# Block-diagonal states and a rearranged opening in a chunked linear-attention and two-MoE kernel

## The chip, the core and the metric

The kernel runs on one NeuronCore of a Trainium2 chip. The metric is the device time of one launch in microseconds; lower is better. TensorE (PE) does the matrix products, VectorE (DVE), ScalarE (ACT) and GpSimd (POOL) the element work, SyncE (SP) issues most DMAs. The profile shows TensorE's granted clock as a share of full speed: 1.0 is 2.4 GHz, 0.5 is 1.2 GHz.

## The reference

```python
def _attn_ref(r, k, v, w, u):            # B, H, S, D = 4, 8, 768, 48
    state = zeros((B, H, D, D))
    for t in range(S):
        kt, vt, rt = k[:, :, t], v[:, :, t], r[:, :, t]
        cur = einsum('bhd,bhe->bhde', u[None] * kt, vt)
        y[:, :, t] = einsum('bhd,bhde->bhe', rt, state + cur)
        state = w[None, :, :, None] * state + einsum('bhd,bhe->bhde', kt, vt)

# x = y as (B*S, H*D) = (3072, 384); then two layers 384 -> 2048 -> 384
h = x @ w_in;  g = max(h, 0) + alpha * min(h, 0);  x = g @ w_out
h = x @ w_in2; g = h * tanh(softplus(h));          x = g @ w_out2
```

## The kernel before

The 3072 tokens are 24 chunks of 128; six chunks are one sequence. A chunk has two units (`v = 2c + x`), each of two head pairs. The two heads of a pair lie in partition rows 0 to 47 and 64 to 111. The scores inside a chunk are made by halving levels (`score`, L1058: 104 small matmul records per unit, into the banks `hid`, `lev` or `acc`), copied into `scores` by ScalarE (`copy_high`, L862) and VectorE (`pick_scores`, L611), and multiplied by v in `attend` (L1084 to L1105). What earlier chunks leave comes from the state.

`state` holds per pair a block of 112 rows and 48 columns: head 0's 48x48 matrix over head 1's. `attend` multiplies it for each head `q` by `r_state` (L1097), which GpSimd has written in two versions per pair, each zero in the other head's rows (`rows_for_state`, L459, with the table `power_split`); the scores' product of the same head (L1103) is added in the same PSUM place. A matmul is given a part of the array by its places: `places[q]` are output partitions 0 to 47 and 64 to 111, so both L1097 and L1103 use one half of the array's columns for each head. In the profile an fp32 matmul is two records, each with its own weight load.

`sum_state` (L1045, L1054) makes a chunk's own sum of k times v, and VectorE's `advance_state` (L590) decays the state and adds that sum, in four instructions of 112x48; `ends_sequence` chunks get a memset (L586) in its place.

The first ten units (`first_tile`, chunks 0 to 4) run before the first matmul of the MoE layers. There TensorE does per unit `score`, in even units `sum_state`, in units 2 to 8 a filler `warm` (L996, a full-array product of the identity), and then `attend` of the unit before. VectorE scales keys (L319), picks scores, advances the state; GpSimd scales queries (L309), makes `r_state` (L459), `k_state` (L486) and `ruk` (L472, L476). Then come six tiles of 16 steps of layer 1 (`up` L1022 into `hid`, VectorE's and ScalarE's activation, `down` L1038 two steps later), in which the remaining units are interleaved at places fixed by `unit_at`, `attended_at` and `chunk_summed_at`. Layer 2 follows without attention.

Before `first_tile` VectorE clears eight buffers and builds tables of powers of w (L572 to L577), SyncE loads decay, the token rows of r and k, bonus, the feature rows of r and k, v, weights and slope in the order of its code, GpSimd clears `rk_rows` and builds `ident` and ten mask parts (L438). Each engine runs its own list in order and meets the others at semaphores.

Of the kernel before, what the change touches and what calls it, by code (L numbers as in the profile page):

```python
# [36 lines left out]
P = 128  # L37
# [46 lines left out]
def build(nc, rk_t, rkv, decay, bonus, slope, weights, out):  # L84
# [4 lines left out]
    with ctx:  # L89
# [20 lines left out]
        sizes = (k_size, q_size, 8 * CHUNK, 2 * PAIRS * P, 4 * PAIRS * CHUNK, 6 * FEATURES)  # L110
# [6 lines left out]
        r_state = r_state.rearrange("p (x h a t) -> p x h a t", x=2, h=2, a=2)  # L117
# [15 lines left out]
        power_split = sb("power_split", [P, 2, PAIRS, CHUNK])  # L133
# [34 lines left out]
        s_small = sem("s_small")  # L168
# [4 lines left out]
        tables_in = sem("tables_in")  # L173
        s_ptok = sem("s_ptok")
# [102 lines left out]

        def token_bank(rep, c):

            return acc[0] if rep == 0 and c % 2 else tok  # L280
# [53 lines left out]
        def _(sp):  # L334
# [46 lines left out]
            load_rk(2)  # L381
            for c in range(2, CHUNKS_PER_TILE + 2):
                load_rows(c)
                load_rk(c + 1)
                if c > 2:
                    fill_holes(sp, c - 3)
                load_v(c)
            load_weights(3)
# [28 lines left out]
        def _(pool):  # L417
            nc.gpsimd.memset(rk_rows[:], 0.0).then_inc(zero_pool, 1)
# [5 lines left out]
            nc.gpsimd.memset(power_split[:], 0.0).then_inc(zero_pool, 1)  # L424
# [30 lines left out]
            def rows_for_state(c, par, x):  # L455
# [3 lines left out]
                nc.gpsimd.tensor_tensor(r_state[0:ROWS, x], spread(rk_rows[0:ROWS, par, 0, pairs], 1, 2),  # L459
                                        power_split[0:ROWS, :, pairs], ALU.mult).then_inc(rstate_done, 1)  # L460
# [7 lines left out]
            def products(c, par, uses):  # L468
# [5 lines left out]
                if isinstance(c, int) and c == 0:  # L474
                    pool.wait_ge(s_small, 32)
                nc.gpsimd.tensor_tensor(ruk[:], ruk[:], bonus_tok[:], ALU.mult).then_inc(s_ruk, 1)  # L476

            def scale_for_state(c, par, uses):
# [4 lines left out]
                if first_tile:  # L483
                    pool.wait_ge(s_ptok, 1)
                heads = k_state[:, par].rearrange("p a (h d) -> p (a h) d", h=2)[:, :, 0:D]
# [4 lines left out]
            def first_tile():  # L490

                scale_for_state(0, 0, 1)
                queries_of(0, 0, 1)
                products(1, 1, 1)
                pool.wait_ge(zero_act, 3)
# [40 lines left out]
            halve_masks(1)  # L536
# [21 lines left out]
        def _(dve):  # L558
            nc.vector.memset(w_pow[:], 0.0).then_inc(s_zero, 1)
            nc.vector.memset(state[:], 0.0).then_inc(s_zero, 1)  # L560
            for buf, value in ((half, 0.5), (shift, 0.5 * SEED_SCALE + SEED_SHIFT), (three_halves, 1.5),
                               (k_state, 0.0), (power, 1.0), (power_rev, 1.0), (tok, 0.0)):
# [18 lines left out]
            def advance_state(c, bank):  # L581

                now, new = state[0:ROWS, c % HELD], state[0:ROWS, (c + 1) % HELD]
                reached(dve, av_done, PER_CHUNK * (c - 1))
                if ends_sequence(c):
                    nc.vector.memset(new, 0.0).then_inc(state_done, 2)  # L586
# [43 lines left out]
            def first_tile():  # L630
# [29 lines left out]
                keys_of(0, 1)  # L660
                dve.wait_ge(s_masks, 2 * LOW + 2)
                for v in range(FIRST):
                    c, x = divmod(v, PER_CHUNK)
                    ends = c == CHUNKS_PER_TILE
                    if v == 0:
                        keys_of(1, 0)
                    if ends and x == 0:
                        x_lo_part(c - 1, 0, c - 1, token_bank(0, c - 1))
                    if x == 0:
                        advance_state(c, token_bank(0, c))  # L670
# [34 lines left out]
            def tile1(t):  # L705

                for j in range(STEPS):
# [3 lines left out]
                    if summing is not None:  # L711
                        advance_state(summing, tok)
# [502 lines left out]
```

## Time and profile before

| | us |
|---|---|
| median of 3 runs | 987.1 (986.12 to 987.58) |
| the profiled execution | 985.91 |
| its span | 984.1 |
| TensorE busy | 964.1 |
| VectorE busy | 668.6 |
| ScalarE busy | 619.4 |
| GpSimd busy | 372.5 |

The span is the time between the first and the last instruction of the profiled execution, whose own device time is 1.8 us more. Busy times of an engine are unions of its records. TensorE's records overlap each other, since a matmul's end is modelled; the step from one start to the next is what it holds the engine for.

### The profile page before, as it was taken

To read this page: it belongs to the slowest core of one execution; us is meant where nothing else is said; L and a number is where in the kernel's file an instruction comes from. 1 tells how busy PE (TensorE), PEld (TensorE's weight loads), DVE (VectorE), ACT (ScalarE), POOL (GpSimd) and SP (SyncE) were. 2 spreads that over 40 slices of the span, in tenths; PEclk is the share of its full clock that TensorE was granted. 3 is DMA by queue.
4 is the path that set the end of the run, shared out by engine and by line. 5 is a ranking of instruction groups with operands and counts; after the bars stand their busy time and mean duration, and the time that the engine had idled before them with its cause. 6 is when DMAs were issued, how large, how long until landed. Compare 5 with 4: busy or idle time off the path is not lost.

```text
span 984.1 us, 24022 instructions
## 1 busy us (share of the span) xinstructions
PE 964.1 (98%) x9504; PEld 785.6 (80%) x9504; DVE 668.6 (68%) x1405; ACT 619.4 (63%) x1274; POOL 372.5 (38%) x664
## 2 busy tenths in 40 slices
PE   6989999999999999999999999999999999999998
PEld 4668778888888888888888888888888888888886
DVE  7897776666666666656653437877777777677775
ACT  6656565445545454555535658878777777787775
POOL 8987687666666676666501430000000000000000
PEclk7799999999999999999999999999999999999999
DMA  6344322111211121111004330000001000000000
GB/s 186 91 134 132 111 62 79 49 49 58 88 46 46 56 84 46 45 46 62 15 8 162 97 128 33 33 1 33 33 33 33 1 32 0 16 16 0 33 1 32
DMA packets 22313, 54.35 MB, mean 55 GB/s; under 512 B 4928, under 2 KB 10432, under 8 KB 22208
## 3 DMA queue, kind: packets, MB, share of 16 engines
q1 hardware_dynamic: 20384, 43.43, 14.8%
q10 hardware_dynamic: 1824, 9.49, 2.4%
q8 instruction: 70, 1.15, 0.5%
q14 instruction: 35, 0.29, 0.1%
HBM read 41.10 MB, written 9.44 MB: 51 GB/s over the span
## 4 chain that ended last, share of the span: by engine, by line
PE 89%; POOL 6%; issue 2%; DMA 1%; DVE 0%; SPq 0%; ACT 0%; POOLq 0%; DVEq 0%; ACTq 0%
PE acc L1038 39%; PE hid L1022 28%; PE lev L1022 10%; PE lev L1080 7%; PE tok L1103 2%; POOL arena L309 2%; PE tok L1097 2%; POOL arena L319 1%; POOL arena L459 1%; PE tok L1054 1%; DMA arena<-rk_t 1%; PE acc L996 1%; POOL arena L486 0%; POOL w_lo L465 0%; POOL ruk L472 0%
## 5 line engine op out<-in xcount | busy, mean ns | idle before, releaser
L1022 PE MATMUL hid<-x_parts,w_hi 128*128 128x512 f32 x864 | 290.2, 390 | 1.6 <-DMA x_parts<-y 0.9
L1038 PE MATMUL acc<-g_hi,w_hi 128*128 128x512 f32 x576 | 231.2, 401 | 0.0
L1038 PE MATMUL acc<-g_hi,w_lo 128*128 128x512 f32 x576 | 225.1, 391 | 0.0
L1022 PEld LDWEIGHTS hid<-x_parts,w_hi 128*128 128x128 f32 x864 | 162.3, 188 | 37.2 <-issue 2.6
L611 DVE COPY_PREDICATED scores<-mask,lev 64x128 f32<-64x128 int8 x420 | 149.7, 356 | 28.8 <-ACT scores L862 17.1
L1022 PE MATMUL hid<-x_parts,w_lo 128*128 128x512 f32 x432 | 168.5, 390 | 0.0
L1038 PE MATMUL acc<-g_lo,w_hi 128*128 128x512 f32 x576 | 162.4, 390 | 0.0
L701 DVE SCALAR_TENSOR_TENSOR hid<-relu_neg,neg_slope,hid 128x512 f32<-128x512 f32 x96 | 72.5, 755 | 124.8 <-ACT hid L907 124.4
L906 ACT ACTIVATE relu_neg<-hid 128x512 f32<-128x512 f32 x96 | 57.3, 596 | 157.2 <-PE hid L1022 155.2
L1038 PEld LDWEIGHTS acc<-g_hi,w_hi 128*128 128x128 f32 x576 | 108.2, 188 | 23.6 <-issue 0.2
L1038 PEld LDWEIGHTS acc<-g_lo,w_hi 128*128 128x128 f32 x576 | 108.2, 188 | 22.9
L1038 PEld LDWEIGHTS acc<-g_hi,w_lo 128*128 128x128 f32 x576 | 108.3, 188 | 21.1
L309 POOL TENSOR_TENSOR arena<-arena,power 112x128 f32<-112x128 f32 x282 | 114.3, 438 | 19.7 <-DVE w_lo L695 19.7
L827 ACT ACTIVATE g_hi<-hid 128x512 fp32r<-128x512 f32 x96 | 57.5, 599 | 72.4 <-DVE hid L701 71.6
L750 DVE SCALAR_TENSOR_TENSOR arena<-arena 128x512 f32<-128x512 f32 x96 | 66.4, 692 | 51.7 <-ACT arena L946 51.7
L319 POOL TENSOR_TENSOR arena<-arena,power_rev 112x128 f32<-112x128 f32 x228 | 92.5, 441 | 16.5 <-PE lev L1080 15.0
L459 POOL TENSOR_TENSOR arena<-arena,power_split 112x512 f32<-112x512 f32 x46 | 58.7, 1277 | 101.7 <-PE tok L1103 99.6
L1022 PE MATMUL lev<-x_parts,w_hi 128*128 128x512 f32 x288 | 96.4, 389 | 0.0
L1022 PEld LDWEIGHTS hid<-x_parts,w_lo 128*128 128x128 f32 x432 | 81.2, 188 | 16.8
L685 DVE TENSOR_TENSOR g_lo<-hid,g_hi 128x512 fp32r<-128x512 f32 x96 | 66.3, 690 | 39.5 <-ACT g_hi L827 39.3
L1080 PEld LDWEIGHTS lev<-arena 48*64 48x64 f32 x4472 | 75.0, 136 | 10.9 <-issue 10.9
L1080 PE MATMUL lev<-arena 48*64 48x32 f32 (+1 forms) x4472 | 79.7, 223 | 2.3 <-DVE arena L309 1.8
(95 smaller groups left out, 1349.1 us busy)
## 6 DMA issues: line engine op xcount, KB each, us to landing
w_raw<-weights SPq DMA_DIRECT2D x32, 384.0 KB, 3.4
arena<-rkv SPq DMA_DIRECT2D x24, 384.0 KB, 3.2
arena<-rk_t SPq DMA_DIRECT2D x48, 192.0 KB, 3.4
arena<-rkv SPq DMA_DIRECT2D x24, 192.0 KB, 2.6
x_dram<-result ACTq DMA_DIRECT2D x6, 768.0 KB, 3.7
arena<-x_dram SPq DMA_DIRECT2D x6, 768.0 KB, 4.3
out<-result ACTq DMA_DIRECT2D x6, 768.0 KB, 3.3
x_parts<-y SPq DMA_DIRECT2D x141, 16.0 KB, 1.8
```

Of the source, the lines that this page charges most:

```text
L309: return engine.tensor_tensor(dst, src, spread(table[0:ROWS, pairs, 0:m], 2, CHUNK // (2 * m)), ALU.mult)
L319: return engine.tensor_tensor(dst, src, spread(table[0:ROWS, pairs, HALF - m:HALF], 2, CHUNK // (2 * m)), ALU.mult)
L459: nc.gpsimd.tensor_tensor(r_state[0:ROWS, x], spread(rk_rows[0:ROWS, par, 0, pairs], 1, 2), power_split[0:ROWS, :, pairs], ALU.mult).then_ ...
L611: nc.vector.copy_predicated(dst, pick, src).then_inc(pick_done if done < 2 * low_levels(rep) - 1 else mask_done, 1)
L685: nc.vector.tensor_tensor(g_lo[:, j % RING], hid[j % 2][:, 0:TILE], g_hi[:, j % RING].bitcast(F32), ALU.subtract).then_inc(glo_done, 1)
L701: nc.vector.scalar_tensor_tensor(hid[j % 2][:, 0:TILE], relu_neg[:, j % 2], neg_slope[:, j:j + 1], hid[j % 2][:, 0:TILE], ALU.mult, ALU.ad ...
L750: nc.vector.scalar_tensor_tensor(root[:, d], eps[:, d], 0.75, seed[:, d], ALU.add, ALU.mult).then_inc(root_done, 1)
L827: nc.scalar.activation(g_hi[:, j % RING], hid[j % 2][:, 0:TILE], ACT.Copy).then_inc(ghi_done, 1)
L906: nc.scalar.activation(relu_neg[:, j % 2], hid[j % 2][:, 0:TILE], ACT.Relu, scale=-1.0)
L1022: last = nc.tensor.matmul(to[:, 0:TILE], w[:, j, kt * P:(kt + 1) * P], x[:, par, kt], start=x is x_hi and w is w_hi and kt == 0, stop=x is ...
L1038: last = nc.tensor.matmul(acc[d][:, 0:TILE], w[:, j, cols], g[:, j % RING], start=j == 0 and g is g_hi and w is w_hi, stop=j == STEPS - 1 ...
L1080: last = nc.tensor.matmul(level_scores(banks, l)[tokens, 2 * q + u], k[rows, tokens], t[rows, wanted], start=True, stop=True)
```

## The change

`state` becomes per pair a 128x128 block with head 0's matrix in rows and columns 0 to 47 and head 1's in rows and columns 64 to 111. So one matmul of a 112x112 stationary operand replaces the two of L1097, and `r_state` needs one version (112x256 in one GpSimd instruction, was 112x512). `power_split` goes.

In the first tile the decay is moved to TensorE: `sum_state` of chunks 1 to 4 first multiplies `state` by a diagonal `state_decay` (four full-array products) and accumulates the chunk's sum on top of it; ScalarE copies the bank into `state` (`advance_state` in ScalarE's list, one 112x512 instruction). In the later tiles VectorE still advances the state, in eight instructions of 48x48.

The opening: VectorE clears less, ScalarE clears `k_state` and `tok` too; `rk_rows` is cleared in two halves; SyncE loads the feature rows of chunk 0 first, then its token rows, bonus, v, the same of chunk 1, and only then weights; the slope has its own semaphore; GpSimd builds the second five mask parts after queries and `k_state` of chunk 0; one of TensorE's first fillers is half as long.

```diff
-        state = sb("state", [P, HELD, PAIRS, D])
+        state = sb("state", [P, HELD, PAIRS, P])
+        state_decay = sb("state_decay", [P, PAIRS, P])
@@ block.sync
             for q in range(2):
                 sp.dma_start(w_pow[HALF * q:HALF * q + D, 0], decay[q]).then_inc(s_decay, 16)
-            load_rk(0)
-            sp.dma_start(bonus_tok[:], bonus.partition_broadcast(P)).then_inc(s_small, 16)
             sp.wait_ge(zero_pool, 1)
             load_rows(0)
+            load_rk(0)
+            sp.dma_start(bonus_tok[:], bonus.partition_broadcast(P)).then_inc(s_bonus, 16)
             load_v(0)
+            sp.wait_ge(zero_pool, 2)
+            load_rows(1)
+            load_rk(1)
+            load_v(1)
             load_weights(0)
-            sp.dma_start(neg_slope[:], slope).then_inc(s_small, 16)
-            load_rk(1)
-            load_rows(1)
-            load_v(1)
-            load_weights(1)
-            load_weights(2)
+            sp.dma_start(neg_slope[:], slope).then_inc(s_slope, 16)
@@ block.gpsimd
-                nc.gpsimd.tensor_tensor(r_state[0:ROWS, x], spread(rk_rows[0:ROWS, par, 0, pairs], 1, 2),
-                                        power_split[0:ROWS, :, pairs], ALU.mult).then_inc(rstate_done, 1)
+                nc.gpsimd.tensor_tensor(r_state[0:ROWS, x], rk_rows[0:ROWS, par, 0, pairs],
+                                        power[0:ROWS, pairs], ALU.mult).then_inc(rstate_done, 1)
@@ first_tile
+                queries_of(0, 0, 1)
                 scale_for_state(0, 0, 1)
-                queries_of(0, 0, 1)
+                halve_masks(1)
                 products(1, 1, 1)
@@ block.vector
             for buf, value in ((half, 0.5), (shift, 0.5 * SEED_SCALE + SEED_SHIFT), (three_halves, 1.5),
-                               (k_state, 0.0), (power, 1.0), (power_rev, 1.0), (tok, 0.0)):
+                               (power, 1.0), (power_rev, 1.0)):
@@ advance_state
                 for p in range(PAIRS):
-                    last = nc.vector.scalar_tensor_tensor(new[:, p], now[:, p], w_pow[0:ROWS, LEVELS, p:p + 1],
-                                                          bank[0:ROWS, CHUNK * p:CHUNK * p + D], ALU.mult, ALU.add)
+                    for q in range(2):
+                        own = slice(HALF * q, HALF * q + D)
+                        last = nc.vector.scalar_tensor_tensor(
+                            state[own, (c + 1) % HELD, p, own], state[own, c % HELD, p, own], w_pow[own, LEVELS, p:p + 1],
+                            by_pair(tok)[own, p, own], ALU.mult, ALU.add)
@@ block.scalar
+            def advance_state(c):
+                act.wait_ge(summed, c + 1)
+                reached(act, av_done, PER_CHUNK * (c - 1))
+                nc.scalar.activation(state[0:ROWS, (c + 1) % HELD], by_pair(token_bank(0, c))[0:ROWS],
+                                     ACT.Copy).then_inc(state_done, 2)
@@ sum_state
+                carried = rep == 0 and c > 0
+                if carried:
+                    pe.wait_ge(decay_in, 1)
+                    pe.wait_ge(state_done, 2 * c)
                 for p in range(PAIRS):
+                    place = by_pair(token_bank(rep, c))[:, p]
+                    if carried:
+                        nc.tensor.matmul(place, state_decay[0:ROWS, p], state[0:ROWS, c % HELD, p], start=True, stop=False)
@@ attend
                     if not begins:
-                        for q, place in enumerate(places):
-                            nc.tensor.matmul(place, state[0:ROWS, c % HELD, p], r_state[0:ROWS, x, q, p % 2],
-                                             start=True, stop=False)
+                        nc.tensor.matmul(by_pair(bank)[0:ROWS, p], state[0:ROWS, c % HELD, p, 0:ROWS],
+                                         r_state[0:ROWS, x, p % 2], start=True, stop=False)
```

On TensorE, a unit in the later tiles (the last rows of `up`, then `attend` and `score`), before:

```order
L1022 MATMUL hid<-x_parts,w_hi 128x512 x3
L1097 MATMUL tok<-arena,state 48x128 x2
L1103 MATMUL tok<-scores,arena 48x128 x2
L1097 MATMUL tok<-arena,state 48x128 x2
L1103 MATMUL tok<-scores,arena 48x128 x2
L1080 MATMUL lev<-arena 64x64 x2
```

and now:

```order
L1037 MATMUL hid<-x_parts,w_hi 128x512 x3
L1118 MATMUL tok<-arena,state 112x128
L1124 MATMUL tok<-scores,arena 48x128 x2
L1118 MATMUL tok<-arena,state 112x128
L1124 MATMUL tok<-scores,arena 48x128 x2
L1102 MATMUL lev<-arena 64x64 x2
```

Each pair's two half-array products with the state have become one that spans 112 of the 128 output partitions, between pairs of half-array products with the scores.

On TensorE in the first tile, from the end of `score` of unit 2 to `attend` of unit 1, before (L1054 is `sum_state`, L996 the filler):

```order
L1080 MATMUL lev<-arena 64x32 x24
L1054 MATMUL acc<-arena 64x48 x8
L996 MATMUL acc<-ident 128x512
L1103 MATMUL tok<-scores,arena 48x128 x4
```

and now (L1072 is the product with `state_decay`, L1076 the chunk's sum):

```order
L1102 MATMUL lev<-arena 64x32 x24
L1072 MATMUL acc<-state,state_decay 128x128
L1076 MATMUL acc<-arena 64x48 x2
L1072 MATMUL acc<-state,state_decay 128x128
L1076 MATMUL acc<-arena 64x48 x2
L1072 MATMUL acc<-state,state_decay 128x128
L1076 MATMUL acc<-arena 64x48 x2
L1072 MATMUL acc<-state,state_decay 128x128
L1076 MATMUL acc<-arena 64x48 x2
L1011 MATMUL acc<-ident 128x512
L1124 MATMUL tok<-scores,arena 48x128 x4
```

Four full-array products have come in, one ahead of each pair's two half-array products.

## Rows read from the trace of the kernel before

**Rows 1.** The page: busy time by engine, the chain by engine, two GpSimd groups.

```profile
PE 964.1 (98%) x9504; PEld 785.6 (80%) x9504; DVE 668.6 (68%) x1405; ACT 619.4 (63%) x1274; POOL 372.5 (38%) x664
...
PE 89%; POOL 6%; issue 2%; DMA 1%; DVE 0%; SPq 0%; ACT 0%; POOLq 0%; DVEq 0%; ACTq 0%
...
L309 POOL TENSOR_TENSOR arena<-arena,power 112x128 f32<-112x128 f32 x282 | 114.3, 438 | 19.7 <-DVE w_lo L695 19.7
...
L459 POOL TENSOR_TENSOR arena<-arena,power_split 112x512 f32<-112x512 f32 x46 | 58.7, 1277 | 101.7 <-PE tok L1103 99.6
```

**Rows 2.** Stretches: length, busy us (records) by engine, granted clock, DMA, GB/s.

```profile
20.00:28.00 8.00, 7.97 (x141) 5.62 (x141) 6.84 (x24) 4.76 (x19) 7.92 (x15) 0.50 0.32 93
34.00:42.00 8.00, 6.01 (x82) 4.05 (x82) 6.75 (x27) 3.61 (x14) 5.82 (x10) 0.57 0.12 38
42.00:66.00 24.00, 21.15 (x597) 14.68 (x590) 20.95 (x70) 15.08 (x56) 22.36 (x36) 1.00 0.45 122
118.00:520.00 402.00, 400.85 (x5548) 327.01 (x5548) 257.19 (x601) 202.59 (x500) 251.11 (x479) 1.00 0.19 56
```

**Rows 3.** Timeline of TensorE, 118.5 to 124.4: start, length, line, shape, count.

```profile
118.75 0.39 PE L1022 MATMUL hid<-x_parts,w_lo 128*128 128x512 f32 x1
118.98 0.84 PE L1022 MATMUL hid<-x_parts,w_hi 128*128 128x512 f32 x3
119.75 0.64 PE L1103 MATMUL tok<-scores,arena 128*48 128x128 f32 x8
120.32 1.82 PE L1080 MATMUL lev<-arena 48*64 48x64 f32 x104
122.07 0.50 PE L1038 MATMUL acc<-g_hi,w_hi 128*128 128x512 f32 x1
122.41 0.39 PE L1038 MATMUL acc<-g_hi,w_lo 128*128 128x512 f32 x1
```

**Rows 4.** Timeline of TensorE, 46.8 to 49.8 (first tile).

```profile
46.83 0.67 PE L1054 MATMUL acc<-arena 128*64 128x48 f32 x16
47.44 1.13 PE L996 MATMUL acc<-ident 128*128 128x512 f32 x2
48.49 0.43 PE L1097 MATMUL tok<-arena,state 112*48 112x128 f32 x4
48.75 0.39 PE L1103 MATMUL tok<-scores,arena 128*48 128x128 f32 x4
48.97 0.39 PE L1097 MATMUL tok<-arena,state 112*48 112x128 f32 x4
```

**Rows 5.** Timeline of TensorE's weight loads, 62 to 64.5: fillers only.

```profile
62.60 0.19 PEld L996 LDWEIGHTS hid<-ident 128*128 128x128 f32 x1 [0.24 <-issue]
63.03 0.19 PEld L996 LDWEIGHTS hid<-ident 128*128 128x128 f32 x1 [0.24 <-issue]
```

**Rows 6.** Timeline of VectorE and TensorE around 132.

```profile
131.63 0.79 DVE L590 SCALAR_TENSOR_TENSOR state<-state,w_pow,tok 112x48 f32<-112x48 f32 x4
...
132.53 0.43 PE L1097 MATMUL tok<-arena,state 112*48 112x128 f32 x4 [1.15 <-issue]
```

**Rows 7.** Timeline of the opening, 0 to 30: VectorE and GpSimd.

```profile
4.38 0.17 DVE L572 TENSOR_TENSOR power<-power,w_pow 112x4 f32<-112x4 f32 x1
4.43 3.91 POOL L438 TENSOR_SCALAR_AFFINE_SELECT mask<-mask 128x64 int8<-128x64 int8 x10
...
9.31 0.29 DVE L319 TENSOR_TENSOR arena<-arena,acc 112x128 f32<-112x128 f32 x1 [1.23 <-DMA arena<-rk_t]
...
11.05 0.99 POOL L476 TENSOR_TENSOR ruk<-ruk,bonus_tok 128x384 f32<-128x384 f32 x1 [1.75 <-DMA neg_slope<-slope]
...
16.29 3.14 DVE L611 COPY_PREDICATED scores<-mask,lev 64x128 f32<-64x128 int8 x8
```

**Rows 8.** Timeline of TensorE in the first tile: a stop, and its end.

```profile
35.99 1.09 PE L1054 MATMUL tok<-arena 128*64 128x48 f32 x14 [2.14 <-issue]
...
65.82 0.47 PE L1022 MATMUL hid<-x_parts,w_hi 128*128 128x512 f32 x1 [0.91 <-DMA x_parts<-y]
```

More of the change, by code:

```diff
@@ L116, in build @@
         queries = queries.rearrange("p (x l n) -> p x l n", x=2, l=LEVELS - 1)
-        r_state = r_state.rearrange("p (x h a t) -> p x h a t", x=2, h=2, a=2)
+        r_state = r_state.rearrange("p (x a t) -> p x a t", x=2, a=2)
         k_state = k_state.rearrange("p (r a t) -> p r a t", r=2, a=PAIRS)
@@ L167, in build @@
         s_decay = sem("s_decay")
-        s_small = sem("s_small")
+        s_bonus = sem("s_bonus")
+        s_slope = sem("s_slope")
         s_table = sem("s_table")
@@ L173, in build @@
         tables_in = sem("tables_in")
+        decay_in = sem("decay_in")
         s_ptok = sem("s_ptok")
@@ L387, in _ @@
                 load_v(c)
+                if c < RAW + 1:
+                    load_weights(c - 1)
             load_weights(3)
@@ L417, in _ @@
         def _(pool):
-            nc.gpsimd.memset(rk_rows[:], 0.0).then_inc(zero_pool, 1)
+            for par in range(2):
+                nc.gpsimd.memset(rk_rows[:, par], 0.0).then_inc(zero_pool, 1)
             nc.gpsimd.memset(mask[:], 1)
@@ L559, in _ @@
             nc.vector.memset(w_pow[:], 0.0).then_inc(s_zero, 1)
-            nc.vector.memset(state[:], 0.0).then_inc(s_zero, 1)
+            nc.vector.memset(zero[:], 0.0).then_inc(s_zero, 1)
             for buf, value in ((half, 0.5), (shift, 0.5 * SEED_SCALE + SEED_SHIFT), (three_halves, 1.5),
-                               (k_state, 0.0), (power, 1.0), (power_rev, 1.0), (tok, 0.0)):
+                               (power, 1.0), (power_rev, 1.0)):
                 last = nc.vector.memset(buf[:], value)
@@ L579, in _ @@
                 dve.wait_ge(s_table, done)
-            def advance_state(c, bank):
-                now, new = state[0:ROWS, c % HELD], state[0:ROWS, (c + 1) % HELD]
+            def advance_state(c):
                 reached(dve, av_done, PER_CHUNK * (c - 1))
+                dve.wait_ge(state_done, 2 * c)
                 if ends_sequence(c):
-                    nc.vector.memset(new, 0.0).then_inc(state_done, 2)
+                    nc.vector.memset(state[0:ROWS, (c + 1) % HELD], 0.0).then_inc(state_done, 2)
                     return
@@ L797, in _ @@
             act.wait_ge(s_zero, 2)
-            zeros = state[:].rearrange("p u a d -> p (u a d)")[:, 0:2 * CHUNK]
-            nc.scalar.activation(keys_flat.rearrange("p (a n) -> p a n", n=zeros.shape[1]),
-                                 spread(zeros, 1, k_size // zeros.shape[1]), ACT.Copy).then_inc(zero_act, 1)
+            for buf in (keys_flat, k_state.rearrange("p r a t -> p (r a t)"), tok):
+                nc.scalar.activation(buf[:], zero[:].broadcast_to(list(buf.shape)), ACT.Copy).then_inc(zero_act, 1)
             act.wait_ge(s_table, 3 * (LEVELS - 1))
@@ L805, in _ @@
             act.wait_ge(s_table, 3 * LEVELS)
-            for q in range(2):
-                rows = slice(HALF * q, HALF * q + D)
-                act.wait_ge(zero_pool, 2)
-                nc.scalar.activation(power_split[rows, q], power[rows], ACT.Copy).then_inc(zero_act, 1)
+            act.wait_ge(s_masks, 2)
+            for p in range(PAIRS):
+                last = nc.scalar.activation(state_decay[0:ROWS, p], ident[0:ROWS], ACT.Copy,
+                                            scale=w_pow[0:ROWS, LEVELS, p:p + 1])
+            last.then_inc(decay_in, 1)
             act.wait_ge(s_ptr, 1)
@@ L998, in _ @@
             pe.wait_ge(s_masks, 2)
-            for _ in range(2):
-                warm(acc[2])
+            for n in (PAIRS, PAIRS // 2):
+                warm(acc[2], n)
             pe.wait_ge(s_table, 3 * LEVELS)
@@ L1053, in sum_state @@
                         h = 2 * p + q
-                        last = nc.tensor.matmul(token_bank(rep, c)[rows, CHUNK * p:CHUNK * p + D], k_state[:, c % 2, p, rows],
-                                                rkv_tok[:, c % 2, 2, D * h:D * (h + 1)], start=True, stop=True)
+                        last = nc.tensor.matmul(place[rows, HALF * q:HALF * q + D], k_state[:, c % 2, p, rows],
+                                                rkv_tok[:, c % 2, 2, D * h:D * (h + 1)], start=not carried, stop=True)
                 last.then_inc(summed, 1)
```

28 lines of the change are left out of this document (13 added, 15 removed).

## The prediction

> **What bounds the kernel now.** I read the page first: TensorE is busy for 964.1 us of the 984.1 us span, the next engine for 668.6, and the chain that ended last is 89% TensorE [rows 1]. Then the stretches: from 118 to 520 us TensorE is busy for 400.85 of 402 us [rows 2], and the layers behind it have the same list without attention. So from the first MoE matmul at 65.82 us [rows 8] the time is the sum of TensorE's steps, and anything added to its list there is paid in full, while GpSimd and VectorE have room (about 251 and 257 of 402 us busy). Only the first 66 us are shared: between 20 and 66 us VectorE, GpSimd and TensorE are all nearly full, and TensorE has clock 0.50 in one long stretch and 0.57 in another [rows 2]. The reader should therefore ask two things: what the change adds to TensorE's list after 66 us, and when the first L1022 starts.
>
> The profiled execution took 985.91 us, 1.2 us under the median of 987.1; I add the differences found in the trace to the median.
>
> **The state product in the later tiles.** Busy times mislead on TensorE, so I take steps from start to start. A group of L1097 in [rows 4] is four records, that is two fp32 matmuls of 128 columns, and and its neighbour L1103, as long, hold the engine for 0.22 us each (48.75 to 48.97 for L1103). A full-array fp32 record of 512 columns holds it for 0.43 us [rows 5], two make a matmul, so 128 columns of a full-array fp32 matmul are 2 x 0.43 / 4 = 0.215 us. The two half-array products therefore already ran side by side: 0.22 us before, 0.215 us after. The array work saved is nothing.
>
> What does change is how often the array passes between full and divided use. The price can be read at each passage that the kernel has now:
> - full to half: the three L1022 records from 118.98 step by 0.23, so the next was due at 119.67; L1103 starts at 119.75, 0.09 us late [rows 3]. The first divided group then takes 0.26 in place of 0.22 (48.49 to 48.75), 0.04 more [rows 4].
> - half to another use: eight L1103 records are two groups of 0.22 and hold 0.57 us (119.75 to 120.32); less the 0.04 of the first group, 0.09 is left [rows 3].
> - the first full-array record behind divided ones: L1038 steps by 0.34 in place of 0.23 (122.07 to 122.41), 0.11 more: its weight load lies bare [rows 3].
> - Check on one inserted full-array product: L996 at 47.44, two records of 0.43, ought to end at 48.30, and L1097 starts at 48.49, 0.19 late, which is 0.11 + 0.09 [rows 4, 5].
>
> Between L1103 and L1097, which are both half-array but of different operands, nothing is lost (48.75 to 48.97) [rows 4]. So it is the division of the array that costs, not a new operand. The Trainium skill, TensorEngine Tiling (Array Packing), section Key Properties, says that changing the tiling mode drains the engine. It gives no duration, and the trace's 0.09 us at a passage agrees with it; by that rule the sign is against this change, and by its absence the sum below would lose its first term.
>
> A unit with a state is now entered from full (L1022), goes half, and leaves: two passages. After the change it is full for pair 0 (no passage behind L1022), half, full for pair 1, half, out: one full-array product is inserted between divided ones. Its price is 0.09 + 0.11 + 0.09 + 0.04 = 0.33, less about 0.02 because 112 columns load sooner than 128 and the array work is 0.01 shorter: 0.31 us. Units 8 to 47 are attended after 66 us, 40 of them; the six units of chunks 6, 12 and 18 begin a sequence and have no state product. 34 x 0.31 = 10.5 us. Bounds: 0 if a passage within an accumulation were free, 34 x 0.36 = 12.2 if the weight load is as dear as L996's and 0.05 is lost on the second load.
>
> GpSimd's shorter r_state product (L459, 1277 ns for 512 elements, so about 0.64 for 256 [rows 1]) saves some 0.6 us x 46, but GpSimd is not what ends anything after 66 us: nothing.
>
> **Advance of the state on VectorE.** Four instructions of 112x48 take 0.79 us [rows 6], 0.2 each; eight of 48x48 about 1.6 if the length goes by columns, which stay 48 (0.8 would be the lower end, if it went by size). Behind them in VectorE's list stand lo_part and the score picks, and TensorE's attend waits for the state. There is one place where it waits already: L590 ends at 132.42, L1097 starts at 132.53 after 1.15 us of idleness [rows 6]. There 0.8 us more is paid unless TensorE has itself become later by then. I take +1.0 for the 15 chunks together, bounds 0 and +2; at the others the cover is up to two microseconds of L1022 between L590 and the attend.
>
> **The first tile.** TensorE gets in chunks 1 to 4 four full-array products each, every one between divided ones: 0.22 + 0.33 = 0.55, four make 2.2, less 0.1 since the first leaves score and not a half-array group; 4 x 2.1 = 8.4 us. The attends of units 2 to 7 add 6 x 0.31 = 1.9. That is 10.3 us at full clock; the shorter filler at the front gives nothing back, since it is ahead of the table. VectorE loses 0.79 a chunk, GpSimd 2 x 0.64; ScalarE gets one 112x512 copy a chunk, for which it has room (4.76 of 8 us busy) [rows 2].
>
> The start comes sooner. VectorE's table starts at 4.38 behind the clears [rows 7]; three big ones go, which is worth between 0 and 2 us, as the decay must have landed; I take 1.3. The keys of chunk 0 wait until 9.31 for the feature rows, and GpSimd until 11.05 for the slope behind a weight load [rows 7]; both waits go, and the keys can start with the tables, 2 us sooner, near 7.2. What is late next is the second half of the masks. GpSimd's list is now five masks (2.0 of the 3.91 us), two ruk products of 1.0, for which the token rows land near 7, six query products of 0.4 [rows 1], one k_state product of 1.0, five masks of 2.0: 7 + 7.4 = 14.4, against 16.29 for the first pick now [rows 7]. So the first pick gains 2 us, not the 4 that the loads gain. Moving the weights later costs nothing: w_hi of slot 1 is first wanted three units on.
>
> Which engine sets the rest? Per chunk at full clock TensorE does 3.5 (two scores of 1.75 [rows 3]) + 2.1 (two L996 of 1.05) + 0.6 (L1054) [rows 4] + 2.0 (attends) = 8.2 us and after the change 8.2 + 2.1 + 0.6 = 10.9. The pace now is (65.82 - 16.29) / 4.5 = 11.0 us a chunk [rows 7, 8], which VectorE alone would bring to 10.2. TensorE becomes the bound of the first tile. Of its 10.3 us more, 2 are met by the earlier start and 2 by its idle time from 42 us on [rows 2]: 6.3 remain. If the 2.14 us stop at 34 us, for which the profile shows no releaser [rows 8], and the slow-clock stretch behind it don't come back, a fuller TensorE gets back 2.1 + 3.4 more: 0.8. I can't tell which; I take +3 for the start of L1022, bounds -4 (TensorE keeps full clock throughout, so VectorE's saving of 2.4 and the 2 us of the start arrive whole) and +6.5.
>
> **Sum.** 10.5 + 1.0 + 3 = +14.5: 987.1 + 14.5 = 1001.6 us. With the bounds of the last two terms this case's own range is 993 to 1006.
>
> **Rivals.**
> - A, the opening wins more than I give it: full clock from about 14 us on, first L1022 near 62, so -4 in place of +3: 994.6. For it: TensorE has more full-array work where the clock fell; against it: at the first fall it waits for VectorE and GpSimd, which it still does. Chance 0.12.
> - B, the passages cost nothing, because the state product and the score product accumulate in one place and the divided weights are loaded ahead; then TensorE's added work is 16 products of 0.22, the opening is VectorE's again and ends 4 us sooner, VectorE's advance costs 1: 987.1 - 3 = 984, faster than before. It decides as soon as a passage is under about 0.03 us. Against it: the 0.09, 0.09 and 0.11 recur to the hundredth at all the passages I looked at. Chance 0.08.
> - C, a second slow-clock stretch or another stop in the first tile, since the added products are twice as dear at half clock: +5 on the forecast, 1006.5. Chance 0.10.
> - D, a free passage only for the later tiles (their weights are loaded under L1022): 10.5 goes, 991. Chance 0.03.
>
> **How the numbers follow.** The forecast has 0.67, A 0.12, B 0.08, C 0.10, D 0.03. The range for 8 in 10 leaves out B, D and half of C: 992 to 1006. A difference under 0.2% (2 us) can't be told from none. Faster by more is B alone, a little less: 0.07; within 0.2%: 0.02; slower 0.91, from the forecast, A, C and D.
>
> **What would show it.** In the profile after: L1118 at two records per pair, 0.22 us of array time, and its step to L1124 near 0.30; from the first L1124 of pair 0 to the first of pair 1 about 0.77 in place of 0.44; a unit from L1118 to L1102 about 1.42 where L1097 to L1080 is 1.02 now, with 0.09 of entry ahead of it that goes. The stretch from the first L1037 to the end should be 10 to 12 us longer than 984.1 - 65.8 = 918.3 us. L1072 to L1076 four times in some 2.7 us. The first pick near 14.4 us, the first L1037 between 62 and 72. I am wrong if the unit keeps its length, or if the first L1037 starts before 61 us.

## The result and the profile after

The changed kernel takes 1007.1 us (1005.58 to 1010.27, 4 runs) against 987.3 for before on the same chip: ratio 1.0203, 95% interval 1.0172 to 1.0235. The forecast of 1001.6 had the sign; the time lies 1.1 us above its range. The profiled execution took 1008.43 us with a span of 1006.4, 22.3 more than before. The medians differ by 19.8: the changed kernel's profiled execution lies 1.3 us over its median and that of before 1.4 us under, so some 2.5 us of what follows belong to the two executions. One execution of the experiments below, one of e2's four, ran at a granted clock of 0.555 and took 1605.6 us; it is left out of every number.

The page first (busy time by engine, the chain by engine, one GpSimd group):

```profile
PE 989.1 (98%) x9376; PEld 800.3 (80%) x9376; DVE 685.3 (68%) x1443; ACT 623.2 (62%) x1283; POOL 347.5 (35%) x664
...
PE 97%; DMA 1%; issue 1%; POOL 1%; DVE 0%; ACT 0%; SPq 0%; DVEq 0%; POOLq 0%; ACTq 0%
...
L467 POOL TENSOR_TENSOR arena<-arena,power 112x256 f32<-112x256 f32 x46 | 33.8, 734 | 121.0 <-PE tok L1124 116.1
```

TensorE has fewer records than in [rows 1] and is busy 25 us longer. GpSimd has lost what was promised (1277 to 734 ns), and nothing waits for it. The stretches (columns as in [rows 2]):

```profile
10.00:20.00 10.00, 7.01 (x233) 6.41 (x232) 6.42 (x22) 7.33 (x26) 9.92 (x21) 0.65 0.53 152
20.00:28.00 8.00, 7.97 (x131) 6.50 (x130) 6.59 (x20) 2.96 (x12) 7.92 (x16) 0.50 0.28 79
28.00:37.00 9.00, 9.00 (x123) 5.43 (x123) 3.08 (x11) 4.42 (x14) 4.59 (x10) 0.51 0.40 111
37.00:66.00 29.00, 28.87 (x664) 20.92 (x662) 23.10 (x76) 18.62 (x65) 22.82 (x38) 1.00 0.39 108
118.00:142.00 24.00, 21.58 (x304) 17.47 (x300) 18.12 (x41) 14.67 (x34) 15.89 (x30) 1.00 0.33 96
142.00:150.00 8.00, 7.92 (x123) 6.39 (x124) 4.89 (x9) 3.57 (x11) 5.89 (x10) 0.57 0.17 52
150.00:520.00 370.00, 369.61 (x4929) 298.20 (x4928) 249.05 (x597) 181.28 (x452) 217.21 (x448) 1.00 0.18 52
```

In the first tile TensorE is full (28.87 of 29 us) and VectorE is not: the bound has moved. The half clock lasts from 13.0 to 36.9 us in one piece (before: 14.4 to 28.1 and 34.9 to 41.7), and a new slow stretch has come at 142.7, outside the first tile, right behind a wait.

The unit in the later tiles, TensorE's timeline:

```profile
192.04 0.84 PE L1037 MATMUL hid<-x_parts,w_hi 128*128 128x512 f32 x3
192.72 0.38 PE L1118 MATMUL tok<-arena,state 112*112 112x128 f32 x2
193.03 0.43 PE L1124 MATMUL tok<-scores,arena 128*48 128x128 f32 x4
193.39 0.47 PE L1118 MATMUL tok<-arena,state 112*112 112x128 f32 x2
193.79 0.43 PE L1124 MATMUL tok<-scores,arena 128*48 128x128 f32 x4
...
50.55 0.49 PE L1072 MATMUL acc<-state,state_decay 112*128 112x128 f32 x2
50.96 0.32 PE L1076 MATMUL acc<-arena 128*64 128x48 f32 x4
51.22 0.49 PE L1072 MATMUL acc<-state,state_decay 112*128 112x128 f32 x2
...
53.23 1.12 PE L1011 MATMUL acc<-ident 128*128 128x512 f32 x2
```

L1118 to L1124 is 0.31, L1124 back to L1118 0.36, then 0.40; with 0.36 to the score behind it (194.15) the unit holds TensorE for 1.43 us where L1097 to L1080 held it for 1.02 plus 0.09 of late entry. That is +0.32. The last four rows are `sum_state` of one chunk: 50.55 to 53.23, 2.68 us where L1054 took 0.60 [rows 4].

Where the 22.3 us are, by three marks that both traces have: the first matmul of `up` comes at 72.80 in place of 65.82 (+7.0); from there to the last score record it is 451.38 in place of 436.33 (+15.0); from there to the last matmul 477.0 in place of 476.7 (+0.3).

### The profile page after: what moved, and what is told of

It reads as the page before. It is cut to its first block, busy times and chain, and to the rows that moved or that the text cites. A ratio compares the mean times of both kernels' runs of the same rounds, so it can differ in the third digit from the quotient of the medians.

```text
span 1006.4 us, 23820 instructions
## 1 busy us (share of the span) xinstructions
PE 989.1 (98%) x9376; PEld 800.3 (80%) x9376; DVE 685.3 (68%) x1443; ACT 623.2 (62%) x1283; POOL 347.5 (35%) x664
## 4 chain that ended last, share of the span: by engine, by line
PE 97%; DMA 1%; issue 1%; POOL 1%; DVE 0%; ACT 0%; SPq 0%; DVEq 0%; POOLq 0%; ACTq 0%
PE acc L1053 40%; PE hid L1037 29%; PE lev L1037 10%; PE lev L1102 8%; PE tok L1124 3%; PE tok L1118 2%; PE tok L1076 1%; PE acc L1011 1%; PE hid L1102 1%; DMA bonus_tok<-bonus 1%; PE acc L1072 0%; DMA x_parts<-y 0%; PE tok L1072 0%; PE acc L1124 0%; DVE scores L622 0%
## 5 line engine op out<-in xcount | busy, mean ns | idle before, releaser
L622 DVE COPY_PREDICATED scores<-mask,lev 64x128 f32<-64x128 int8 x420 | 149.7, 356 | 41.9 <-ACT scores L877 27.8
L1053 PEld LDWEIGHTS acc<-g_hi,w_lo 128*128 128x128 f32 x576 | 108.6, 189 | 21.1
L467 POOL TENSOR_TENSOR arena<-arena,power 112x256 f32<-112x256 f32 x46 | 33.8, 734 | 121.0 <-PE tok L1124 116.1
```

What stands on the lines that cost most here:

```text
L467: nc.gpsimd.tensor_tensor(r_state[0:ROWS, x], rk_rows[0:ROWS, par, 0, pairs], power[0:ROWS, pairs], ALU.mult).then_inc(rstate_done, 1)
L622: nc.vector.copy_predicated(dst, pick, src).then_inc(pick_done if done < 2 * low_levels(rep) - 1 else mask_done, 1)
L1053: last = nc.tensor.matmul(acc[d][:, 0:TILE], w[:, j, cols], g[:, j % RING], start=j == 0 and g is g_hi and w is w_hi, stop=j == STEPS - 1 ...
```

## The experiments

Each ratio is to before on the same chip. e2 to e5 ran on one chip, e6 to e9 on a second, e10 to e12 on a third, where before took 986.0, 986.3 and 985.9 us; so between such groups a difference of 1 us between medians says nothing. The three stretches between the marks are named first `up`, middle, tail, and the first pick is VectorE's first L622 (L611 before), which brings the first scores into `scores`. "Waits" are the times by which a step of TensorE in the middle exceeds its group's usual step by more than 0.2 us: 2.1 us in sum before (0.4, 0.5 and 1.2 at 72, 117 and 131 us), 4.3 after. The slow stretch at 142.7 takes 6.8 us at half clock, which loses 3.4. With 34 units at 0.32 that makes 10.9 + 2.2 + 3.4 = 16.5 for the +15.0 of the middle; the 1.5 us too much I could not place.

**The state product back in half-array form**, on the changed kernel (e2_half_state):

```diff
-   matmul(by_pair(bank)[0:ROWS, p], state[0:ROWS, c % HELD, p, 0:ROWS], r_state[..], start=True, stop=False)
+   for q, place in enumerate(places):
+       matmul(place, state[0:ROWS, c % HELD, p, HALF * q:HALF * q + D], r_state[..], start=True, stop=False)
```

> The changed kernel with one edit in attend: the state product is again two half-array matmuls per pair, one per head, from the block's own 48 columns, with the one r_state version. The block-diagonal state, the first tile's sums on TensorE and the opening stay. Theory (passages of the array between full and divided use cost 0.31 us a unit): 40 units x 0.31 = 12.4 us less than the changed kernel, near 995, and a unit from its first L1118 record to L1102 takes 1.02 us, with entry 0.09 late, as in the kernel before. Rival (the price is in the new operands, a 112-row state with a 128-column pitch, or in the later waits): the unit stays at 1.42 us and the time within 2 us of 1007.

995.9 us (993.1 to 996.2, 3 runs), ratio 1.0093 [1.0062, 1.0124]: 11.2 us of the 20 are this edit by the medians, 10.9 by the ratios. The same block and the same `r_state`, twice the products, and the unit is as short as before, 188.58 to 189.60:

```profile
187.80 0.84 PE L1037 MATMUL hid<-x_parts,w_hi 128*128 128x512 f32 x3
188.58 0.42 PE L1119 MATMUL tok<-arena,state 112*48 112x128 f32 x4
188.83 0.40 PE L1125 MATMUL tok<-scores,arena 128*48 128x128 f32 x4
189.05 0.40 PE L1119 MATMUL tok<-arena,state 112*48 112x128 f32 x4
```

First `up` is at 69.44 and the middle takes 442.8: 8.6 less than in the changed kernel, which is 10.9 less in the units and 1.2 more in waits (5.5), with 1.1 not placed. The other 3.4 us are in the first tile: six units at 0.32 are 1.9, and the half clock lasted 17.1 us there in place of 23.9. The middle is still 6.4 over before, so something else costs there.

**Nothing but the eight instructions**, on the kernel before, later tiles alone (e3_eight_before):

```diff
-   for p in range(PAIRS): scalar_tensor_tensor(new[:, p], now[:, p], ...)          # 112x48, all chunks
+   for p in range(PAIRS): for q in range(2): scalar_tensor_tensor(state[own, ...]) # 48x48, chunks 5 to 23
```

> The kernel before with one edit: in the later tiles VectorE advances the state in eight instructions of 48x48 in place of four of 112x48; the form of the state is untouched. Theory (instruction form sets the length: the eight take 2.2 us in the changed kernel against 0.79 for four, and the wait at chunk 7 grows by 1.4 and pulls a slow-clock stretch behind it): +1.4 us at chunk 7, 0.5 to 1 at chunk 6, 0.5 at chunk 13, and 0 or about 3.4 for the clock: 989.5 to 993. Rival (the longer waits come from TensorE's changed timing and not from VectorE): within 1 us of 987.3.

990.7 us, 1.0039 [1.0015, 1.0063]: +4.7 by the medians, 3.9 by the ratio, +5.9 in the middle of the profiled run, as its theory had it. Its timeline at chunk 7, VectorE and TensorE, and the stretch behind:

```profile
132.39 2.20 DVE L596 SCALAR_TENSOR_TENSOR state<-state,w_pow,tok 48x48 f32<-48x48 f32 x8
...
134.69 0.43 PE L1104 MATMUL tok<-arena,state 112*48 112x128 f32 x4 [2.35 <-issue]
...
136.00:144.00 8.00, 8.00 (x115) 6.69 (x110) 5.64 (x13) 2.51 (x7) 7.28 (x12) 0.57 0.36 97
```

The eight take 2.20 us, not 1.6; the wait of 1.15 in [rows 6] has become 2.35, one of 2.25 has come at 110 us, and from 136.6 the clock is 0.5 for 6.8 us. The waits are 5.2 us in place of 2.1, and the slow stretch loses 3.4.

**The eight ordered by head** instead of by pair, on the changed kernel (e5_by_head):

```diff
-   for p in range(PAIRS):
-       for q in range(2):
+   for q in range(2):
+       for p in range(PAIRS):
```

> The changed kernel with the eight 48x48 instructions of VectorE ordered by head, so that four in a row use the same partitions. Theory A (VectorE loses its overlap of instructions when the partitions change from one to the next): steps of 0.18 in place of 0.28, the eight take about 1.5 us, and the time falls by 1 to 4 us. Theory B (a 48x48 instruction at these operands steps by 0.28 whatever its neighbour): the eight take 2.2 us as before and the time stays at 1007 within 2.

```profile
143.90 1.63 DVE L600 SCALAR_TENSOR_TENSOR state<-state,w_pow,tok 48x48 f32<-48x48 f32 x8
```

1006.8 us, 1.0201 [1.0176, 1.0225]. The group falls from 2.20 to 1.63 us, so seven changes of start row cost against one. The 1 to 4 us that theory A wanted for the kernel did not come: the medians differ by 0.3 us, and the interval is 2.4 us to either side. The profiled execution was the slowest of five (1012.9 us); it has a second slow stretch in the first tile (56.7 to 63.5, first `up` 76.65), and 10.2 us of half clock that begin at the end of a wait, at 145.4. The durations are the same (263 and 264 ns), only the step to the next shrinks, from 0.277 to about 0.18. The Trainium skill, VectorE: DVE Perf Modes, section Two Vector instructions with no wait between them, states the rule: an instruction whose operands start in another 32-partition quadrant than those before waits until these have finished. The trace agrees: each of the alternating instructions starts some 0.015 us after the one before has ended, and 7 x 0.277 + 0.26 = 2.20; with like start rows the next one starts 0.08 us before the end.

**The decayed sums in half-array form too**, on e2 (e6_half_sum); the state is cleared once and ScalarE copies the two diagonal blocks apart:

```diff
-   matmul(place, state_decay[0:ROWS, p], state[0:ROWS, c % HELD, p], start=True, stop=False)
+   for q in range(2):
+       matmul(place[rows, HALF*q:HALF*q + D], state_decay[0:ROWS, p, rows], state[.., HALF*q:HALF*q + D], ..)
```

> The half-array state product kernel with one more edit: in the first tile the decayed state too is multiplied in half-array products (64 columns of the decay diagonal, 48 of the state, for each head), so no full-array product stands in the sums; ScalarE copies only the heads' own blocks, in two instructions. Theory (the four full-array products with their passages cost 2.1 us a chunk at full clock, more at half clock, and this is what made the first MoE matmul late): first L1037 near 65, 4 us before the 69.4 of the half-array state kernel, time near 991 to 992. Rival (the first tile is late because of the opening's waits, bonus and masks, or because of the slow clock itself): first L1037 stays at 68 to 70, time near 996.

988.2 us, 1.0005 [0.9979, 1.0032]; 7.7 less than e2 by the medians and 8.7 by the ratios. One chunk's sum:

```profile
46.40 0.32 PE L1081 MATMUL acc<-state,state_decay 112*64 112x48 f32 x4
46.55 0.29 PE L1086 MATMUL acc<-arena 128*64 128x48 f32 x4
46.67 0.29 PE L1081 MATMUL acc<-state,state_decay 112*64 112x48 f32 x4
...
47.47 0.70 PE L1018 MATMUL acc<-ident 128*128 128x512 f32 x1
...
65.99 0.47 PE L1044 MATMUL hid<-x_parts,w_hi 128*128 128x512 f32 x1 [0.66 <-DMA x_parts<-y]
```

1.07 us where the full-array form took 2.68, with the same sums. First `up` is at 65.99 (e2: 69.44), waits 3.7 (e2: 5.5), and there is no slow stretch in the middle (437.9). The theory had 991 to 992 us, all of it from the first tile. There 3.5 us were saved, though the products alone are 4 x 1.6 = 6.4 us at full clock; the other 4.9 are in the middle, 1.8 of waits and 3.4 of the clock that didn't fall. That these 4.9 come from the edit and not from another course of the first tile is not shown.

**The opening alone**, on the kernel before (e4_opening): loads, clears on ScalarE, split masks, own waits as in the change; `power_split`, which that kernel needs, is cleared behind the first five masks, and ScalarE clears the first state. In the changed kernel VectorE also scales the first keys of chunk 1 before it waits for the masks, and has no state to advance; here both still stand between the masks and the first pick.

```diff
+   zero = sb("zero", [P, 1]);  s_bonus, s_slope in place of s_small
+   scale_for_state(0, 0, 1);  halve_masks(1)            # second half ahead of chunk 1
-   nc.gpsimd.memset(power_split[:], 0.0)                # ahead of the masks
+   nc.gpsimd.memset(power_split[:], 0.0)                # behind the first five
```

> The kernel before with the rearranged opening alone: load order, weights late, clears on ScalarE, rk_rows cleared in two halves, masks in two parts, own waits for bonus and slope. State, r_state and the sums stay as before (power_split and state slot 0 are cleared a little later than before). Theory (the opening gives about 2 us at the first scores, and the added TensorE work of the first tile is what made it later): first L1022 1 to 3 us before 65.8, time 984.5 to 986. Rival (the late masks or late weights are what delays the first tile): first L1022 later than 66 us, time over 988.

988.7 us, 1.0032 [1.0016, 1.0047]. The first score starts at 9.74 in place of 11.92, but the first pick at 18.41 and first `up` at 68.41, as the rival had it: VectorE waits 3.41 us for the masks, and the keys and the state take it from 16.52 to 18.41.

```profile
16.52 1.27 DVE L322 TENSOR_TENSOR arena<-arena,acc 112x128 f32<-112x128 f32 x6 [3.41 <-POOL mask L442]
```

**The opening with the masks in one piece** (e8_opening_clean), against e4; `power_split` and `state` are cleared where they were, `k_state` and `tok` still on ScalarE:

```diff
-               halve_masks(1)                           # in the first tile
+           halve_masks(1)                               # directly behind halve_masks(0)
+           nc.gpsimd.memset(power_split[:], 0.0)        # ahead of the masks again
+           nc.vector.memset(state[:], 0.0)              # ScalarE's clear of it goes
```

> The kernel before with the new load order, k_state and tok cleared on ScalarE, rk_rows cleared in two halves, own waits for bonus and slope, weights 1 and 2 late; the masks stay together and power_split is cleared where it was. The earlier try of the opening had moved a clear and the masks so that the first pick came at 18.41. Theory (the loads give what they promised once nothing is put in their place): first pick 14 to 15 against 16.29, first L1022 1 to 2 us earlier than 65.8, time 984 to 985.5. Rival (the slow-clock stretches of the first tile hide any gain at the start): first L1022 within 1 us of 65.8 and time unchanged within 1 us.

986.6 us, 0.9990 [0.9963, 1.0016]: no change that can be told. VectorE's and GpSimd's timeline:

```profile
10.08 1.00 POOL L481 TENSOR_TENSOR ruk<-ruk,bonus_tok 128x384 f32<-128x384 f32 x1 [0.53 <-DMA bonus_tok<-bonus]
...
15.90 1.37 DVE L618 COPY_PREDICATED scores<-mask,lev 64x128 f32<-64x128 int8 x3
```

The score starts 2.2 us sooner and the pick 0.4 [rows 7]. The bonus holds GpSimd until 10.08 now, so its products, queries and `k_state` of chunk 0 are through at 14.42 (15.39 before), and VectorE, which has to advance the state ahead of the pick, waits 1.15 us for the chunk's sum behind them. First `up` is at 65.96 (before 65.82), with 20.5 us of half clock ahead of it as before: the time is the rival's, but that the slow clock hid a gain is not shown.

**The masks in one piece** on the changed kernel (e7_masks_together):

```diff
             halve_masks(0)
+            halve_masks(1)
-                halve_masks(1)
```

> The changed kernel with one edit: GpSimd builds all ten mask parts at once ahead of its first product, as in the kernel before. In the changed kernel VectorE waited 2.34 us for the late five (first pick at 15.77) and GpSimd stood 1.95 us waiting for the token rows where they would have fitted. Theory: first pick near 14, time 1 to 2 us less than the changed kernel's 1007, as TensorE's load then sets the first tile. Rival (TensorE bounds the first tile whatever the picks do): no change in the first L1037, within 1 us of 1007.

1005.0 us, 1.0176 [1.0118, 1.0233]. First pick 14.90 in place of 15.77, first `up` 69.68 in place of 72.80, slow clock 13.7 to 30.7. Half clock for 17.1 us in place of 23.9 is alone worth 3.4 us, so the trace can't say what the 0.9 us of the pick gave first `up`. The 2.1 us between the medians are less than the interval is wide; what the trace shows is whose wait goes. This is it, in the changed kernel (GpSimd, then VectorE):

```profile
7.48 1.00 POOL L480 TENSOR_TENSOR ruk<-arena 128x384 f32<-128x384 f32 x1 [1.95 <-DMA arena<-rkv]
9.48 1.00 POOL L484 TENSOR_TENSOR ruk<-ruk,bonus_tok 128x384 f32<-128x384 f32 x1 [1.00 <-DMA bonus_tok<-bonus]
...
13.76 1.87 POOL L446 TENSOR_SCALAR_AFFINE_SELECT mask<-mask 128x64 int8<-128x64 int8 x5
...
15.77 1.39 DVE L622 COPY_PREDICATED scores<-mask,lev 64x128 f32<-64x128 int8 x3 [2.34 <-POOL mask L446]
```

**A full-array product put into the unit of the kernel before**, the identity times itself, 128 columns, into a bank nobody reads then: beside the half-array ones, right behind `up` (e10_beside), or between the two pairs (e11_between).

```diff
+                if rep: matmul(lev[:, 0, 0:P], ident, ident)                 # e10: ahead of the first pair
+                    if rep and p > 2 * x: matmul(lev[:, 0, 0:P], ident, ident) # e11: between the pairs
```

> The kernel before with one product added to each of the 40 units attended in the later tiles: ident times ident, full array, 128 columns, into the free level bank, right behind the full-array records of up and ahead of the first half-array product. In every unit the wait for the picks moves to the top of attend. Theory (only passages between full and divided use cost): it joins the full-array stretch, so it costs its array time alone, 0.215 us a unit, 8.6 us in all: 995 from 986.3. Rival (a full-array fp32 product of its own costs 0.5 us or more wherever it stands, for its weight loads): 20 us or more.

> The same added product, but between the two pairs of the unit, among half-array products, where the changed kernel has its second state product. Theory: 0.215 for the array and 0.33 for leaving and entering divided use, 0.54 us a unit, 21.8 us in all: 1008, 13 us over the kernel that has it beside. Rival (place does not matter): the same time as the kernel that has it beside.

TensorE's timeline of e10, then of e11:

```profile
189.32 0.38 PE L1096 MATMUL lev<-ident 128*128 128x128 f32 x2
189.63 0.43 PE L1101 MATMUL tok<-arena,state 112*48 112x128 f32 x4
189.89 0.39 PE L1107 MATMUL tok<-scores,arena 128*48 128x128 f32 x4
```

```profile
194.54 0.39 PE L1107 MATMUL tok<-scores,arena 128*48 128x128 f32 x4
194.86 0.49 PE L1097 MATMUL lev<-ident 128*128 128x128 f32 x2
195.28 0.43 PE L1101 MATMUL tok<-arena,state 112*48 112x128 f32 x4
```

e10 991.0 us, 1.0052 [1.0030, 1.0073]; e11 1003.2, 1.0169 [1.0130, 1.0209]. One and the same product costs 0.22 us where the array is full anyway (0.31 less the 0.09 of entry that it takes over) and 0.55 between divided ones (a unit of 1.57 in place of 1.02): the place costs 0.33. Over 40 units that would be 13.2 us; measured are 12.0 between the middles of the two traces and 12.1 between the medians.

Both kernels took 4 to 5 us less than forecast (995 and 1008). The middles grew by 6.3 and 18.3 us, where 40 units at 0.22 and 0.55 would be 8.8 and 22.0: waits of before are taken up by the added work (waits 1.2 and 0, before 2.1), and 1.6 us in each I could not place. In e10 the first tile, which the edit doesn't touch, took 1.8 us less, with 10.2 us of half clock in place of 20.5.

**Two versions built from the findings.** Half-array carried sums and ScalarE's copy on e8, so the state as before and VectorE advancing it only in the later tiles, four wide (e9_half_carried):

```diff
+   for q in range(2): matmul(token_bank(..)[rows, ..D], state_decay[0:ROWS, p, rows], state[0:ROWS, c % HELD, p], ..)
-   advance_state(c, token_bank(0, c))                   # VectorE, first tile
+   nc.scalar.activation(state[0:ROWS, (c + 1) % HELD], token_bank(0, c)[.., 0:D], ACT.Copy)
```

> A candidate that keeps from the change only what costs TensorE no passage: the kernel before's form of the state and its four wide VectorE instructions in the later tiles, the clean opening, and in the first tile the decay on TensorE in half-array products (64 columns of the diagonal, 48 of the state) with ScalarE's copy in place of VectorE's 0.79 us. Theory: TensorE gets 0.5 us a chunk more and VectorE 0.79 less in chunks 1 to 4, so the first L1022 comes 1 to 3 us before that of the clean opening, time 982 to 985. Rival (TensorE, not VectorE, sets the first tile because of the slow clock): first L1022 equal or later, time 985 to 988.

984.2 us (982.4 to 986.7, 12 runs), 0.9963 [0.9938, 0.9988]: under before by 0.1 to 0.6%, and the only version that is. The time is what the theory had, but the trace does not show where it comes from: the profiled execution was next to the slowest (986.7 us), its first `up` came at 66.76, later than in e8 (65.96) and before, and its middle takes 436.2 us with waits of 2.6. First pick 15.01. And the changed kernel with all three repairs, half-array products, masks together, by head (e12_block_best, its diff being those of e2, e6, e7 and e5):

> The block-diagonal form with everything found so far: half-array state products, half-array sums in the first tile, the masks built together, and VectorE's eight instructions ordered by head. Against the kernel with half-array sums (988.15): VectorE's advance falls from 2.2 to 1.6 us, the waits at chunks 6 and 7 by 0.5 each, the first pick comes 1 us sooner. Theory: 986 to 987.5, level with the kernel before. Rival (the late masks and the order of the eight are inside other waits): 988.

985.6 us, 1.0014 [0.9990, 1.0039], 21.5 under the changed kernel and level with before; first `up` 63.66 with 10.2 us of half clock, middle 436.7, waits 2.6. Three of its twelve runs took about 992 us, so its mean is 1.6 us over its median.

## Why the prediction was right and wrong

- **The state product (+10.5): right.** +0.32 per unit was measured for 0.31, and the step from the first L1124 to the second is 0.76 for 0.77. The mechanism was isolated: e2 takes the term away with block and `r_state` unchanged, and e11 less e10 prices the place at 0.33, the sum of the four passages of [rows 3, 4]. Two half-array products cost no more array time than one full-array product, as [rows 4] had it, so taking one away saved nothing. B and D are out: a free passage, in all places or in the later tiles, isn't there.
- **VectorE's advance (+1.0, bounds 0 and +2): mis-sized, the first step that failed.** e3 measured +4.7 for it alone (the interval's ends make it +1.5 to +6.2). Two things failed. Eight take 2.20 us, not 1.6: I had "1.6 if the length goes by columns" and didn't ask what the change of start rows does; 1.63 is what e5 measured with one change in place of seven. And I wrote of "one place where it waits"; there are three in the changed kernel's trace, at chunks 6, 7 and 13 (1.05, 2.66 and 0.55 us), and behind the second the clock falls to 0.5 for 6.8 us, 3.4 us more. The clock's cost stood nowhere in this term. In the changed kernel itself the middle has 4.1 us beyond its units (15.0 less 10.9). Not all of these waits come from the eight: e4, which keeps the four instructions, has 1.0 us at chunk 6 and 1.4 at chunk 7. The row of the changed kernel:

```profile
139.78 2.20 DVE L600 SCALAR_TENSOR_TENSOR state<-state,w_pow,tok 48x48 f32<-48x48 f32 x8
...
142.08 0.44 PE L1118 MATMUL tok<-arena,state 112*112 112x128 f32 x2 [2.50 <-issue]
```

- **The first tile (+3 taken, +7.0 in the profiled run): mis-sized, the second step that failed.** Its work was right: 2.68 us a chunk's sum for a predicted 2.7. What failed is how much of the added 10.3 us would be given back: I counted on 2 from the start and 2 of idle time, and took the middle between nothing more and "gets back 2.1 + 3.4 more: 0.8". From the first pick to first `up` TensorE was busy for 54.5 us in place of 43.7 and idle for 2.6 in place of 5.9. The stop at 34 us did go, and so did most of the idle time behind it (28.87 of 29 us busy from 37 us on, 26.15 in the same stretch before), together 3.3 us, though ahead of first `up` TensorE now waits 1.4 us for the layer's first input (0.9 before). The pick gave 0.5. The slow clock gave nothing: it grew from 20.5 to 23.9 us, of which 21.1 in place of 18.6 behind the pick, 1.25 us more lost. So 9.5 us of work at full clock + 1.25 - 3.3 - 0.5 are the 7.0. The two stretches, before and now (columns as in [rows 2]):

```profile
16.29:65.82 49.53, 43.68 (x1114) 31.64 (x1111) 43.20 (x145) 30.79 (x110) 45.74 (x77) 0.81 0.38 101
...
15.77:72.80 57.03, 54.46 (x1118) 38.97 (x1115) 41.22 (x129) 32.30 (x114) 42.59 (x77) 0.82 0.37 104
```

  A sum that falls into the slow clock takes 4.45 us in place of 1.03, so 3.4 more, not 2.1:

```profile
23.33 0.79 PE L1072 MATMUL acc<-state,state_decay 112*128 112x128 f32 x2
24.05 0.46 PE L1076 MATMUL acc<-arena 128*64 128x48 f32 x4
24.44 0.80 PE L1072 MATMUL acc<-state,state_decay 112*128 112x128 f32 x2
```

  And "the first pick near 14.4" came at 15.77: token rows and bonus held GpSimd for 1.95 and 1.00 us where I had them landed by 7, and the late masks held the pick for 2.34. e8 shows no measurable gain of the opening even without the late masks, though it lacks the changed kernel's earlier keys. Where the slow clock lies was not controlled in any run, so the split between work and clock is read from one profiled execution of each kernel. Rival A is out. C came in part: no second stretch in the first tile, but a longer one. That its 1006.5 is nearest to the measured 1007.1 is luck, since C left VectorE's term at +1.0.
- **The sum of the medians.** Taking away in steps: 1007.1, less 11.2 (state product), less 7.7 (decayed sums, with the waits and the clock that hang on them), less 2.6 (masks and order by head) is e12's 985.6. The last step is not sure: e6 and e12 ran on different chips, and their ratios to before there, 1.0005 and 1.0014, show no difference. e12 keeps the eight instructions, ordered by head, and is level with before; whether the carried sums and ScalarE's copy, which e9 has too, make up for them was not tested in one step.
- **Open.** What decides that the clock falls behind a wait. In four profiled runs (after, e2, e3, e5) a stop of 2.15 to 2.73 us at chunk 7 came with a fall to 0.5, 0.6 to 1.9 us behind its end and in e5 0.2 us ahead of it, and the runs with at most 1.3 us there kept full clock behind it; but e3's stop of 2.25 us at 110 and e2's of 1.88 at 114 were followed by nothing, e7's of 1.33 at 114.5 by a fall at 116.0, and no run set the stop alone. Nor is it settled why e5, with its shorter advance, is no faster: TensorE still stopped for 2.15 us at chunk 7 (2.50 in the changed kernel). Where the slow clock lies in the first tile moved in every variant and was not controlled.

## What to carry to other kernels

On TensorE count passages between full and divided use of the array, not products: keep neighbouring products in one tiling, even if it takes two small ones for a big one. On VectorE count instructions and changes of start partition; a small operation that the bound engine waits for can be dearer than its busy time: in four profiled runs here a stretch of slow clock began at the longest such wait. Before loads are put first, follow the list of the engine that uses them: here the loads gained 2.2 us for the first score and 0.4 for the first pick.

## What the runs showed of the hardware

- A full-array product of 128 columns costs 0.22 us among full-array ones and 0.55 between divided ones (e10, e11).
- VectorE steps between 48x48 instructions at 0.277 us when the start rows alternate between 0 and 64, and at about 0.18 when they stay ((1.63 - 0.277 - 0.26) / 6), as between 112x48 ones ((0.79 - 0.26) / 3). The records' durations are near 260 ns in all cases and don't show it.
- Behind stops of 2.3 to 2.7 us in the later tiles TensorE's granted clock was 0.5 for 6.8 us in three profiled runs (after, e2, e3); behind another stop of 2.25 us in e3 it stayed at 1.00.
